# Residual of the first hidden block on VectorE, and fewer warm-up products

### Which function is being tuned?

```python
state = alpha[:, :, t, :, None] * state + einsum('bhd,bhe->bhde', k[:, :, t], v[:, :, t])
y[:, :, t] = einsum('bhd,bhde->bhe', q[:, :, t], state)
...
h = x @ w_in                                       # first layer
g = maximum(h, 0) + alpha * minimum(h, 0)
x = g @ w_out
...
h = x @ w_in                                       # second layer, own weights
g = where(h >= 1, h, where(h <= -1, 0, (h + 1) ** 2 / 4))
return g @ w_out
```

### What does the change do?

The subtraction g_lo = g32 - g_hi of the 16 steps of block 0 goes from GpSimd to VectorE, which does that of step s + 1 right behind the activation of step s + 2 (for step 0: behind the activation of step 1). From block 1 on GpSimd does it as before, with a wait for the count of those made. The warm-up has 14 products in place of 24.

```diff
-WARM = 24
+WARM = 14
...
             def hidden_lo(s):                       # GpSimd
                 w_ = width(s // FT)
-                ge(pool, g_hi_done, s + 1)
+                pool.wait_ge(g_lo_done, s)
+                pool.wait_ge(g_hi_done, s + 1)
                 ge(pool, hidden_used, s + 1 - G_RING)
                 nc.gpsimd.tensor_tensor(g_lo[:, s % G_RING, 0:w_], g32[:, s % G32_RING, 0:w_],
                                         g_hi[:, s % G_RING, 0:w_].bitcast(F32), ALU.subtract).then_inc(g_lo_done, 1)
...
-                    if s == 0:
-                        hidden_lo(0)
-                    if s + 1 < STEPS:
+                    if FT <= s + 1 < STEPS:
                         hidden_lo(s + 1)
...
+            def hidden_lo(s):                       # VectorE
+                w_ = width(s // FT)
+                dve.wait_ge(g_hi_done, s + 1)
+                ge(dve, hidden_used, s + 1 - G_RING)
+                nc.vector.tensor_tensor(g_lo[:, s % G_RING, 0:w_], g32[:, s % G32_RING, 0:w_],
+                                        g_hi[:, s % G_RING, 0:w_].bitcast(F32), ALU.subtract).then_inc(g_lo_done, 1)
...
             for s in range(AHEAD):
                 activate(s)
+            hidden_lo(0)
             split_w(EARLY)
...
                     activate(s + AHEAD)
+                    if s + 1 < FT:
+                        hidden_lo(s + 1)
                     if n == 0 and f + EARLY + 1 < FT:
                         split_w(f + EARLY + 1)
```

### Where does the old version spend its time?

The page is one execution under the profiler, slowest core; times in us unless marked ns, Lnnn a source line. Parts: engine busy times, 40 slices in busy tenths (PEclk is TensorE's granted clock), DMA queues, the critical chain, the costliest instruction groups (busy, mean ns, idle before and its releaser), DMA issues.

```text
span 898.2 us, 14308 instructions
## 1 busy us (share of the span) xinstructions
PE 889.9 (99%) x5746; PEld 754.1 (84%) x5746; DVE 443.3 (49%) x617; ACT 299.4 (33%) x563; POOL 298.6 (33%) x267
## 2 busy tenths in 40 slices
PE   9999999999999999999999999999999999999998
PEld 8899988888888888888888888888888888888886
DVE  6997865656566565641255633333333333333332
ACT  4544332233223222322344432232332232322222
POOL 4433222323223222322243343343343343343332
PEclk9999999999999999999999999999999999999999
DMA  9622112012020202002023000100100100100101
GB/s 301 201 81 76 46 41 80 29 52 68 13 80 1 80 1 80 19 1 71 1 89 104 20 1 1 36 1 0 36 1 1 36 0 1 36 1 0 36 1 35
DMA packets 32002, 39.46 MB, mean 44 GB/s; under 512 B 2112, under 2 KB 25152, under 8 KB 31936
## 3 DMA queue, kind: packets, MB, share of 16 engines
q1 hardware_dynamic: 31696, 38.44, 14.1%
q10 hardware_dynamic: 240, 0.11, 0.0%
HBM read 33.82 MB, written 4.72 MB: 43 GB/s over the span
## 4 chain that ended last, share of the span: by engine, by line
PE 94%; DVE 1%; issue 1%; ACT 0%; DVEq 0%
PE y_ps L835 14%; PE y_ps L836 14%; PE y_ps L837 14%; PE h_ps L835 10%; PE h_ps L837 10%; PE h_ps L836 10%; PE a_ps L835 3%; PE a_ps L836 3%; PE a_ps L837 3%; PE a_ps L778 2%; PE a_ps L770 2%; PE t_ps L835 1%; PE t_ps L836 1%; PE t_ps L837 1%; PE t_ps L753 1%; PE a_ps L753 1%
## 5 line engine op out<-in xcount | busy, mean ns | idle before, releaser
L392 POOL TENSOR_TENSOR g_lo<-g,g_hi 128x512 fp32r<-128x512 f32 (+1 forms) x208 | 254.8, 1225 | 582.1 <-ACT g_hi L484 581.2
L835 PE MATMUL y_ps<-g_lo,w_hi 128*128 128x512 f32 (+1 forms) x624 | 233.1, 374 | 0.6 <-POOL g_lo L392 0.5
L836 PE MATMUL y_ps<-g_hi,w_hi 128*128 128x512 f32 (+1 forms) x624 | 232.5, 373 | 0.0
L837 PE MATMUL y_ps<-g_hi,w_lo 128*128 128x512 f32 (+1 forms) x624 | 232.5, 373 | 0.0
L477 ACT ACTIVATE g<-h_ps 128x512 f32<-128x512 f32 (+1 forms) x151 | 83.5, 553 | 352.8 <-PE h_ps L837 348.7
L651 DVE SCALAR_TENSOR_TENSOR g<-g 128x512 f32<-128x512 f32 x96 | 66.5, 692 | 227.6 <-ACT g L477 227.6
L835 PE MATMUL h_ps<-x_lo,w_hi 128*128 128x512 f32 (+1 forms) x453 | 170.3, 376 | 1.6 <-DVE att L593 0.8
L837 PE MATMUL h_ps<-x_hi,w_lo 128*128 128x512 f32 (+1 forms) x453 | 166.3, 367 | 0.0
L836 PE MATMUL h_ps<-x_hi,w_hi 128*128 128x512 f32 (+1 forms) x453 | 166.1, 367 | 0.0
L644 DVE SCALAR_TENSOR_TENSOR g<-g,slopes,h_ps 128x512 f32<-128x512 f32 (+1 forms) x112 | 74.7, 668 | 133.2 <-ACT g L477 132.4
L835 PEld LDWEIGHTS y_ps<-g_lo,w_hi 128*128 128x128 f32 x624 | 117.4, 188 | 22.3 <-issue 1.5
(11 more groups left out here) (104 smaller groups left out, 804.9 us busy)
## 6 DMA issues: line engine op xcount, KB each, us to landing
qk_sb<-qk SPq DMA_DIRECT2D x24, 448.0 KB, 5.0
y_all<-w SPq DMA_DIRECT2D x16, 384.0 KB, 10.8
alpha_sb<-decays SPq DMA_DIRECT2D x23, 224.0 KB, 3.5
v_sb<-v SPq DMA_DIRECT2D x24, 192.0 KB, 2.9
y<-y_all SPq DMA_DIRECT2D x18, 256.0 KB, 2.8
qk_sb<-w SPq DMA_DIRECT2D x8, 384.0 KB, 3.0
alpha_sb<-w SPq DMA_DIRECT2D x4, 384.0 KB, 3.8
att<-w SPq DMA_DIRECT2D x4, 384.0 KB, 2.9
```

The costliest lines, as they stand in the source:

```text
L392: nc.gpsimd.tensor_tensor(g_lo[:, s % G_RING, 0:w_], g32[:, s % G32_RING, 0:w_], g_hi[:, s % G_RING, 0:w_].bitcast(F32), ALU.subtract).the ...
L835: nc.tensor.matmul(out_, wh, lo, start=start, stop=False)
L836: nc.tensor.matmul(out_, wh, hi, start=False, stop=False)
L837: last = nc.tensor.matmul(out_, wl, hi, start=False, stop=stop)
```

### How fast was the old version?

| | before |
|---|---|
| time, median of 3 (us) | 898.91 |
| time of the profiled execution (us) | 899.91 |
| its span in the profile (us) | 898.2 |
| TensorE busy, whole span | 889.9 us (99%) |
| VectorE busy, whole span | 443.3 us (49%) |
| GpSimd busy, whole span | 298.6 us (33%) |
| VectorE busy in tenths, first four slices of 22.5 us | 6, 9, 9, 7 |
| g_lo by GpSimd (128x256), mean of 15 between 21 and 66 us | 926 ns |

### Did it help?

The edit hardly moved the run time (+0.26%).

The changed kernel takes 901.76 us (median of 11; 901.56 to 901.93) against 899.17 us for the kernel before, timed beside it; ratio 1.0026, 95% interval 1.0018 to 1.0034. It is slower by 0.26%, and the time lies outside the range.

The account below looks back on a forecast made before the run. VectorE, never free mid-block, and TensorE pace each other in block 0; from about 66 us TensorE runs without a break. Terms -1.2 + 5.5 - 4.0 = +0.3, some 0.6 less: -0.3 us, so 898.6 us, range 896.7 to 900.9.

Parts of the forecast that it names:

- The start, -1.2 us: Start of block 0: with ten warm-up products fewer, the chain through mask, outputs and turn comes about 1.2 us earlier.
- The work on VectorE, +5.5 - 4.0: Block 0: 16 subtractions add 5.3 to 5.8 us to VectorE; about 4 us of stretching by GpSimd comes back.
- From 42.5 to 54 us the chain runs on TensorE, where an added subtraction costs nothing, so some 0.6 us less: Block 0, 42.5 to 54 us: TensorE paces, so added VectorE subtractions are free there; 0.6 us off the sum.
- the way to the other side: Second products wait for VectorE's queue and half the stretching returns: -1.2 + 5.5 - 2.0 = +2.3 us, 901.2 us; slower: 0.21.
- the sum: Block 0: -1.2 + 5.5 - 4.0 = +0.3 us, some 0.6 us less for the TensorE-paced part: -0.3 us.

### Why was the prediction wrong?

The main cause of the loss is that block 0's subtractions are on VectorE. With 14 warm-up products and the subtractions left on GpSimd the kernel took 898.58 us; with the subtractions on VectorE besides (and one added wait on GpSimd instead of one in each step) it took 900.5 us. The traces agree: from VectorE's first activation (its last operation on g of a step) to the second masking of attention scores block 0 takes 46.69 us in place of 44.77, and 44.78 with the fewer warm-up products alone. The second cause is the wait that the change adds in front of every GpSimd subtraction of the later blocks: with that wait kept for one step only, the 901.76 us became the 900.5 us just named. In the traces: -1.30 us at the start, +1.92 in block 0, +1.32 in block 1, together +1.94.

**The start, -1.2 us: right.** The prediction let the first activation come 1.2 us earlier; it starts 1.30 us earlier. With the fewer warm-up products alone the lead is still 1.27 us in block 2. That gains and losses of the first part arrive at the end one for one held within 0.1 us in every run.

**The work on VectorE, +5.5 - 4.0: right in kind, somewhat too dear.** The prediction charged 5.5 us for the subtractions and took 4.0 us off for VectorE's other work, which GpSimd would no longer stretch. Fifteen of the 16 subtractions fall into block 0's stretch and occupy 0.33 to 0.34 us each from start to next start, 5.0 us; VectorE is busy only 0.77 us more, so 4.2 us came back. The Trainium skill, "SBUF — State Buffer", section "SBUF: two separate sides", says that the port pair of VectorE and GpSimd is an exclusive lock: against a GpSimd operation that reads SBUF, a VectorE operation with two SBUF inputs either gets it first and holds it for the whole instruction, or waits. The traces agree in direction: beside a GpSimd subtraction that starts 0.05 us earlier (0.74 us) the scan takes 1.77 in place of 1.23 us, and beside a scan that keeps its 1.23 us the subtraction takes 1.74 in place of 0.74 us. The later one's extra time, 0.54 or 1.00 us, is less than the whole time of the other.

**"From 42.5 to 54 us the chain runs on TensorE, where an added subtraction costs nothing, so some 0.6 us less": this step failed.** In the kernel before TensorE ran from 42.5 us to the end of step 13's second product without a break, so it had no idle time in which a wait could be hidden; and each of its second products needs a g_lo, which now stood behind other work in VectorE's queue. Up to 42 us, where VectorE paced, the subtractions cost 0.15 us net: seven waits of TensorE, 2.9 us in sum, were paid for by VectorE's faster work. From there on three waits for g_lo, 0.19, 0.67 and 0.48 us, turned TensorE's lead of 1.14 us (its products start that much earlier than in the kernel before) into a delay of 0.59 us at the second round of attention scores, a loss of 1.73 us, of which the listed waits are 1.34 and small gaps the rest; 0.4 us of that was lost by 54 us and the rest behind it. VectorE then stood until these scores came (1.29 us in place of 0.96). With the last three subtractions of the block back on GpSimd the third of these waits was gone, and 0.67 us returned (899.83 us).

The wait behind VectorE's queue was listed as the way to the other side, with 901.2 us; the mechanism was named, and given too little weight. That 901.2 lies near 901.76 is in part luck: it let only half of the stretching come back, where nearly all of it did, and had nothing for block 1.

The place in the queue is not the whole of it. With the subtraction moved ahead of the attention's work and of the activation, the first two of the three waits were gone and TensorE kept its lead to 57.4 us; but behind that, activations came later and TensorE waited for them, and the kernel took 901.53 us against 900.5. Whether an order that moves the subtraction ahead only in the middle of the block would do better was not tried.

**What the sum left out: block 1, +1.32 us.** The prediction has no term for the diff's extra wait. It delays a GpSimd subtraction by 0.05 to 0.06 us, and that is enough for GpSimd to lose its head start of 0.04 to 0.05 us on VectorE's scan or scaling; the subtraction then takes 1.28 or 1.74 us in place of 0.74, and TensorE's second product comes later, at three places by 0.28, 0.75 and 0.29 us. Put into the kernel before and nothing else changed, the wait alone costs 2.6 us by the traces (902.4 us). The Trainium skill, "Perfetto Trace Analysis", section "Identifying Dependency Chains", notes that an instruction that waits on several engines may have separate semaphore instructions ahead of it; the rows agree as far as they show the 0.05 us and "issue" as what ended the idle time (8.0 us in block 1, none before), but no row shows such an instruction itself. In the blocks of 512 columns the same wait moved nothing: the delay stays at 1.94 us.

So the forecast of 898.6 us missed 901.76 by 3.2 us: 1.0 us in block 0 (5.5 - 4.0 - 0.6 = +0.9 expected, +1.92 measured), 1.3 us in block 1, which was not in the sum, and less 0.1 us at the start; the other 0.9 us is that the forecast was counted from 898.91 us, the median of three executions of the kernel before, while its profiled execution took 899.91 us.

### What carries over to other kernels?

Work that is moved from a slow helper to an engine that releases the bottleneck is not priced by the busy time it adds: here 0.77 us of busy time cost 1.92 us. Look instead at each stretch in which the bottleneck runs without a break, and ask when the thing it needs next will now be ready: there each listed wait cost at least its length, while 2.9 us of waits in a stretch paced by the other engine cost 0.15 us. Read the synchronisation of a diff as timed code: where two engines start within 0.05 us of each other on work that slows the other's, a wait that is always fulfilled can decide who is first; here it cost 1.3 us. Of a change made of two parts, time each part alone: the fewer warm-up products were worth having by themselves, 1.1 us by the medians.

### What did the runs show of the hardware that was not expected?

A semaphore wait on GpSimd that is always fulfilled costs 0.05 to 0.06 us: beside the first product scan of block 1 the subtraction starts 0.48 and 0.49 us behind the start of the rounding in the two kernels without it, and 0.54 us in the two kernels with it. Which of the two engines is ahead decides who pays: a GpSimd subtraction of 128x256 that starts 0.05 us before a scan takes 0.74 us and the scan 1.77; when both start in the same hundredth of a microsecond, it takes 1.74 us and the scan 1.23. From first start to last end the pair takes about as long either way (1.82 and 1.74 us).
